# Attention and two expert layers on one core: identity products taken out of the routing, slot probabilities moved into the first expert tile

### What is the reference?

```
logits = x @ w_gate; local_gate = sigmoid(x @ w_local)
for b, s in order:
    fresh_e = argmax(logits[b, s])
    e = fresh_e if s == 0 or local_gate[b, s] < 0.5 else prev_e
    prev_e = e
    p = softmax(logits[b, s])
    out[b, s] = p[e] * (relu(x[b, s] @ w1[e]) @ w2[e])
```

### Which lines change?

The five calls of `warm` and the function itself go. The wait for `ytok_done`, which stood ahead of TensorE's first routing step, now stands ahead of the `val_id` products. The 18 `val_p` products become a function `slot_probs`, called behind `tile_x(0, 1)` inside the first tile. On VectorE `split_we_lo(0, 0)` and `x_lo(0)` come directly behind `tables`; `val_p` and `turn_tab` follow them, and `p_slot` is made inside the first tile, ahead of `split_we_lo(0, 1)`. Since `one_a`, `val_p` and `one_b` now live on until then, they are placed where the high part of the second expert's `w2` will be written.

```
+        val_id = place("work", "val_id", [G, NG, TILES + 1], R32)
+        texp = place("work", "texp", [P, TILES])
+        te_cmp = place("work", "te_cmp", [P, TILES, NE])
+        assert top["work"] <= top["w_exp"] + 32 * K
+        top["work"] = top["w_exp"] + 48 * K
         one_a = place("work", "one_a", [G, NG, TILES])
-        val_id = place("work", "val_id", [G, NG, TILES + 1], R32)
         val_p = place("work", "val_p", [G, NG, 2 * TILES], R32)
         one_b = place("work", "one_b", [G, NG, P], R32)
-        texp = place("work", "texp", [P, TILES])
-        te_cmp = place("work", "te_cmp", [P, TILES, NE])
...
-            def warm(n):
-
-                for _ in range(n):
-                    mm(ps[:, 6, 0:P], ident_r[:, :], ident_r[:, :], start=True, stop=True)
-
-            pe.wait_ge(ytok_done, 3 * NSTEP)
             pe.wait_ge(rt_dve, 1)
...
-            warm(4)
...
-            warm(4)
...
-            warm(6)
...
-            warm(50)
+            pe.wait_ge(ytok_done, 3 * NSTEP)
             for g in range(NG):
...
-            pe.wait_ge(rt_dve, 7)
-            for g in range(NG):
-                last = mm(ps[:, 5, 0:2 * TILES], one_b[:, g, :], val_p[:, g, :], start=(g == 0), stop=(g == NG - 1))
-            last.then_inc(rt_pe, 1)
-            warm(30)
-
             pe.wait_ge(tables, 1)
+
+            def slot_probs():
+
+                pe.wait_ge(rt_dve, 7)
+                for g in range(NG):
+                    last = mm(ps[:, 5, 0:2 * TILES], one_b[:, g, :], val_p[:, g, :], start=(g == 0), stop=(g == NG - 1))
+                last.then_inc(rt_pe, 1)
...
             tile_x(0, 1)
+            slot_probs()
             tile_ht(0)
...
                 if first:
+                    dve.wait_ge(rt_pe, 6)
+                    link(vec.tensor_copy(p_slot[:, :], ps[:, 5, 0:TILES]))
+                    link(vec.tensor_tensor(p_slot[:, :], ps[:, 5, TILES:2 * TILES], p_slot[:, :], ALU.add))
                     split_we_lo(0, 1)
...
+            dve.wait_ge(tables, 1)
             total = nc.vector.value_load(total_tab[0:1, 0:1], min_val=NTOK // P, max_val=TILES)
             split_we_lo(0, 0)
             x_lo(0)
+            link(vec.tensor_tensor(ptok[0:G], ptok[0:G], rsum[0:G], ALU.mult))
...
+            vec.tensor_scalar(turn_tab[:, :], turn_end[:, :], 1.0 / P, float(TILES), ALU.mult, ALU.min).then_inc(turns_known, 1)
             tile_vec(0, lambda: None, first=True)
```

More of the change, by code:

```diff
@@ L1324, in _ @@
             vec.tensor_scalar_add(idx_slot[:, 0:TILES], ps[:, 4, 0:TILES], FAR).then_inc(tables, 1)
[L1326 to L1341, removed]
             def turn_of(t):
@@ L1395, in _ @@
             x_lo(0)
+            link(vec.tensor_tensor(ptok[0:G], ptok[0:G], rsum[0:G], ALU.mult))
+            link(vec.tensor_copy(ptok_hi[0:G], ptok[0:G]))
+            link(vec.tensor_tensor(ptok_lo[0:G], ptok[0:G], ptok_hi[0:G].bitcast(F32), ALU.subtract))
+            vec.tensor_tensor(val_p[:, :, 0:TILES], one_a[:, :, :], last_axis(ptok_hi[0:G, 0, :].bitcast(F32), TILES), ALU.mult)
+            vec.tensor_tensor(val_p[:, :, TILES:2 * TILES], one_a[:, :, :], last_axis(ptok_lo[0:G, 0, :], TILES),
+                              ALU.mult).then_inc(rt_dve, 1)
+            link(vec.tensor_tensor(by_turn_e[:, :, :], by_turn[:, :, :], mid_axis(room_cum[:, :], NE), ALU.mult))
+            link(vec.tensor_reduce(turn_end[:, :], by_turn_e[:, :, :], AX.X, ALU.add))
+            link(vec.tensor_scalar(late[:, :], ids, last_used[:, 0:1], float(TILES * P), ALU.is_ge, ALU.mult))
+            link(vec.tensor_tensor(turn_end[:, :], turn_end[:, :], late[:, :], ALU.add))
+            vec.tensor_scalar(turn_tab[:, :], turn_end[:, :], 1.0 / P, float(TILES), ALU.mult, ALU.min).then_inc(turns_known, 1)
             tile_vec(0, lambda: None, first=True)
```

### What does the profiler show before the change?

One profiled execution on the slowest core, in us unless ns is written; L12 is line 12 of the kernel. 1 busy time (PEld: TensorE's weight loads), 2 busy tenths in 40 slices (PEclk: granted clock), 3 DMA queues, 4 the chain that ended last, 5 costly groups with the idle time before them and its releaser, 6 DMA issues.

```text
span 809.3 us, 13256 instructions
## 1 busy us (share of the span) xinstructions
PE 776.0 (96%) x4105; PEld 681.3 (84%) x4106; DVE 467.6 (58%) x794; ACT 350.1 (43%) x673; POOL 156.7 (19%) x179
## 2 busy tenths in 40 slices
PE   5999999999999999999999988999999999999994
PEld 4787878876899999999999978878888878888883
DVE  7678787876686848577583736342221664444261
ACT  4676776766743426171532301042212654343250
POOL 3244445453200000000010000111211212122121
PEclk9999999999999999999999995599999999999998
DMA  5556666451000010101001012682100167161000
GB/s 171 184 185 202 197 206 196 136 173 40 24 0 1 1 40 1 40 1 40 1 1 39 1 78 105 218 312 95 52 26 31 39 214 267 46 227 37 15 26 9
DMA packets 42326, 74.38 MB, mean 92 GB/s; under 512 B 9334, under 2 KB 19734, under 8 KB 42276
## 3 DMA queue, kind: packets, MB, share of 16 engines
q1 hardware_dynamic: 38676, 64.30, 23.7%
q0 software_dynamic: 3600, 9.44, 3.2%
HBM read 65.30 MB, written 10.56 MB: 94 GB/s over the span
## 4 chain that ended last, share of the span: by engine, by line
PE 91%; DVE 5%; ACT 2%; issue 1%; ACTq 0%; POOL 0%; DVEq 0%; POOLq 0%
PE ps L678 20%; PE ps L679 19%; PE ps L680 19%; PE ps L631 12%; PE ps L609 4%; PE ps L610 3%; PE ps L584 3%; PE ps L802 2%; PE ps L731 2%; PE ps L668 2%; PE ps L587 1%; DVE sig L1196 1%; PE ps L773 1%; ACT we_hi L982 1%; PE ps L758 0%
## 5 line engine op out<-in xcount | busy, mean ns | idle before, releaser
L631 PE MATMUL ps<-pT,v_sb 128*128 128x320 f32 (+4 forms) x448 | 113.2, 376 | 0.0
L631 PEld LDWEIGHTS ps<-pT,v_sb 128*128 128x128 f32 (+1 forms) x448 | 76.9, 194 | 19.6 <-issue 8.6
L678 PE MATMUL ps<-we_hi,hT_hi 128*128 x176 | 73.3, 417 | 1.3 <-DVE o_sb L1373 1.3
L678 PE MATMUL ps<-we_hi,xgT_hi 128*128 x176 | 70.6, 401 | 2.2 <-DVE xgT_lo L1358 2.2
L679 PE MATMUL ps<-we_lo,xgT_hi 128*128 x176 | 70.2, 399 | 0.0
L680 PE MATMUL ps<-we_hi,xgT_lo 128*128 x176 | 70.1, 398 | 0.0
L679 PE MATMUL ps<-we_lo,hT_hi 128*128 x176 | 69.4, 394 | 0.0
L680 PE MATMUL ps<-we_hi,hT_lo 128*128 x176 | 69.3, 394 | 0.0
L1008 ACT ACTIVATE hT_hi<-ps 128x512 fp32r<-128x512 f32 x44 | 26.2, 599 | 97.2 <-PE ps L802 51.1
L678 PE MATMUL ps<-ksq_hi,wm_hi 128*128 128x384 f32 x192 | 65.7, 342 | 0.9 <-DVE yT L1206 0.9
L678 PE MATMUL ps<-xm_k_hi,wm_hi 128*128 128x384 f32 x192 | 64.8, 338 | 1.7 <-DVE ksq L1177 1.7
(11 more groups left out here) (200 smaller groups left out, 1699.3 us busy)
## 6 DMA issues: line engine op xcount, KB each, us to landing
we_raw<-w SPq DMA_DIRECT2D x12, 2048.0 KB, 9.1
qk_raw<-qkT SPq DMA_DIRECT2D x32, 576.0 KB, 3.8
v_sb<-v SPq DMA_DIRECT2D x16, 320.0 KB, 5.2
inv<-inv_scratch SPq DMA_DIRECT2D x32, 144.0 KB, 4.4
y_scratch<-ytok SPq DMA_DIRECT2D x6, 768.0 KB, 3.4
wm_raw<-w_k SPq DMA_DIRECT2D x8, 256.0 KB, 4.9
wm_raw<-w_v SPq DMA_DIRECT2D x8, 256.0 KB, 5.5
wm_raw<-w_r SPq DMA_DIRECT2D x4, 256.0 KB, 5.1
```

Of the source, the lines that this page charges most:

```text
L631: last = mm(ps[:, OUTB + half, q0 - 256 * half:q1 - 256 * half], v_sb[0:rows, j % 2, c, cols], pT[0:rows, i % 2, at + q0:at + q1], start=( ...
L678: mm(dst, a_hi, b_hi, start=(k == 0), stop=False)
```

### What were the times without the change?

| | |
|---|---|
| median of 3 runs | 810.57 us (810.52 to 811.26) |
| the profiled execution's own time | 811.15 us |
| its span, first to last instruction | 809.3 us |
| TensorE busy with products | 776.0 us, 96% |
| VectorE busy | 467.6 us, 58% |
| ScalarE busy | 350.1 us, 43% |
| GpSimd busy | 156.7 us, 19% |
| mean granted TensorE clock | 0.97 of full speed |

### Did it help?

Faster: a run takes 1.1% less time than it did.

| | before | after |
|---|---|---|
| median | 810.8 us (810.52 to 811.26, 4 runs) | 801.42 us (800.92 to 802.92, 4 runs) |
| ratio | | 0.9887, 95% interval 0.987 to 0.9904 |
| profiled execution, its own time | 811.15 us | 801.8 us |
| its span | 809.3 us | 800.0 us |

By the ratio of the medians the change is 9.2 us faster. The forecast was 800.5 us, between 799.2 and 803.0. Run again beside the last two experiments, on another chip than the first eight experiments, the change measured 801.22 us, a ratio of 0.9879 (0.9864 to 0.9895).

What follows compares the result with a forecast made beforehand. TensorE's program order and VectorE's chain behind it were taken to set the tiles' start. The terms -11.0 (earlier first product), +0.5 (inside tile 0) and +0.4 (clock) gave -10.1 us: median 800.5 us, range 799.2 to 803.0.

Steps and rivals of the forecast that it cites:

- What bounds the kernel: In the routing, PE's program order and VectorE's chain, not data, set the tiles' start; from tile 0 on PE bounds.
- Step 1, carry: In the routing, carry's product no longer waits behind four identity products: a gain of 0.27 us, between 0 and 0.35.
- Step 3, tables: In the routing, the val_id products end at 499.7 instead of 503.7, so tables come 4.0 us earlier.
- Step 4, gather: Ahead of tile 0, gathers issued at 500.9, both landed by 505.8; transposes run 504.3 to 505.4, at worst to 506.9.
- Step 5, high part of the rows: On ScalarE, free at 505.0 and first reading a number from a table: runs from 506.0 to 506.6.
- Steps 6 and 7: On VectorE, w1's low half 502.2 to 506.8, low part of rows from 506.73; tile 0's first product at 507.74.
- Step 2, the start of the high half of w1: On ScalarE, starts at 501.09, 0.27 us sooner, lasts 3.90 us and ends at 505.0.
- What is added inside tile 0: The moved val_p products take 2.0 us, partly covered by PE's idle time: +0.5 us, ends 0.3 and 1.15.
- The second weight load: Issued at 505.8, landed at 514.9, wanted by ScalarE at 517.0: hidden, with 2 us to spare.
- The clock: Rises 4.3 us behind tile 0's first product instead of 3.5, costing +0.4 us, ends 0 and 0.8.
- The forecast's own sign of being wrong: Around tile 0's start, the forecast counts as wrong if the clock reads 0.50 past 514.
- The rivals: Late w2 load 7%; late clock 7%; tables no sooner 4%; slower, clock kept low without identity products 3%; no effect 1%.

Runs made afterwards that it cites:

- the last two experiments: e9 and e10, measured beside a repeat of the unaltered change, which took 801.22 us.
- the first eight experiments: e1 to e8, the follow-up runs measured in earlier sessions; medians from 798.74 to 805.97 us.
- e1: Kernel before with only the 94 identity products taken out, val_p, p_slot and the w1 split in old order; 805.61 us.
- e2: The change with the group of 50 identity products put back ahead of the val_id products; 803.81 us.
- e3: The change with the group of 30 identity products put back ahead of tile 0's transposes; 803.26 us.
- e7: The change with the first expert's number written in, so its w1 loads as soon as the last rows are stored; 798.74 us, one run.
- e9: The change with 20 identity products put back behind the product of the counts, where TensorE idles; 799.45 us.
- e6: The change with the 18 val_p products made twice, the first time into an unread bank; 805.97 us, one run.
- e8: The change with val_p and its 18 products moved ahead of tile 0's transposes, p_slot behind the low part of tile 0's rows; 801.09 us.
- e4: The change with 10 identity products of 512 columns behind the val_id products and 8 behind tile 0's transposes; 799.92 us.
- e10: The change with both the 20 identity products of e9 and the 512-column products of e4; 798.49 us.

### Why was the prediction right?

*What bounds the kernel*: right. The program order of TensorE and, behind it, that of VectorE set the start of the tiles (e1, e2, e3).

*Step 1, carry*: 0.37 us where 0.27 were forecast. TensorE began `carry`'s product at 483.94, 5.01 us behind the first read of the logits, against 5.38 before. *Step 3, tables*: `idx_slot` at 19.69 instead of 23.70, 4.0 us as forecast. *Step 4, gather*: transposes at 24.20 on that scale, 503.1; forecast 504.3, which is 24.3 behind 480.04. *Step 5, high part of the rows*: wrong, at no cost. A microsecond was set aside between the end of ScalarE's high half and `x_hi`, for reading a number from a table. In the change `x_hi` began at 505.08, right at the end of the high half; the w1 chain ended last all the same. *Steps 6 and 7*: VectorE began 1.09 us behind ScalarE, and the first product 1.00 us behind the low part of the rows, both as read.

*Step 2, the start of the high half of w1*: the step that was wrong in its mechanism. It was put at 501.09, as the old time less the 0.27 us of step 1, which assumes a load of unchanged length. The load was issued 0.39 us sooner, but took 9.25 us to ScalarE instead of 7.84. The 1.4 us, less the 0.1 that the load was issued sooner than forecast, are all of the gap in R (9.72 for 11.0). By e7 and e9 the cause is an instruction packet that came to lie inside the load once the 64 identity products ahead of the `val_id` products were gone; in e9, 20 of them put back moved it out and L fell to 7.99. The forecast had counted the removed instructions as time on TensorE and not as bytes that are fetched. Its worst end of 10.2 for this term did not hold.

*What is added inside tile 0*: forecast +0.5 with ends of 0.3 and 1.15; measured +0.33 (e6, e8). The lower end was right: `tile_h(1)` began at 519.60, with no idle time behind the eight transposes of 518.75, so the two table reads between them held nothing up.

*The second weight load*: right. It was issued at 504.68, and ScalarE began its split at 517.98 without a wait for SyncE. VectorE had `p_slot` done in between at no cost:

```profile
517.98 3.90 ACT L977 ACTIVATE we_hi<-we_raw 128x1024 fp32r<-128x1024 f32 x4
...
518.95 0.18 DVE L1362 COPY p_slot<-ps 128x25 f32<-128x25 f32 x1
...
519.38 4.63 DVE L1330 TENSOR_TENSOR we_lo<-we_raw,we_hi 128x1024 fp32r<-128x1024 f32 x4
```

*The clock*: the mechanism was right, the size off. Forecast a rise 4.3 us behind the first product, measured 6.1, outside the ends of 3.5 and 5.05; it cost 1.19 us instead of 0.4. Two stretches of 1 us, 0.50 up to 514 and 0.98 behind it:

```profile
513.00:514.00 1.00, 1.00 (x3) 0.75 (x3) 0.00 (x0) 0.00 (x0) 0.00 (x0) 0.50 0.17 64
514.00:515.00 1.00, 1.00 (x6) 0.78 (x5) 0.00 (x0) 0.00 (x0) 0.00 (x0) 0.98 0.00 0
```

The forecast's own sign of being wrong, a clock of 0.50 past 514, stood on its edge: the rise was at 514.0. Two rises in one trace were too few to bound it: over the eleven profiles without wide products it lay 3.5 to 6.2 us behind the first product. The 14 products of the Trainium skill's page ("TensorE: Matmul & The Clock Gate", Part 1), with the estimate of 1.2 us, are what this profile had: 6.1 us hold 14 products of 0.43 us. Before has only one profile, with the earliest rise of the eleven. The mean granted clock of its executions runs from 0.969 to 0.971, a spread as wide as the change's 0.975 to 0.977. So the rise probably moves in before as well, and a forecast of the median would have done better with 0 for this term; R and X alone give -9.4.

*The sum*: -9.3 in the spans against -10.1. Two terms were 1.3 and 0.8 us too good, one 0.2 too bad, and the profile after happened to enter the routing 1.1 us sooner. Without that the profiled execution would have taken 802.9, the edge of the range; that it came out at 801.8 was luck. The medians (810.8 to 801.42, and 811.21 to 801.22 in the last session) put the change at 9.4 and 10.0 us, near the 9.4 of R and X.

*The rivals*: none came as such, though the clock rose later than the forecast's ends. The advice of the Trainium skill ("TensorE: Matmul & The Clock Gate", section "Why this matters for your kernels") against an idle TensorE was no reason against this change: the 128-column products kept TensorE busy and the clock low. In e4, where wide products fill the waits, following it took 2.8 us off H.

### What carries over to other kernels?

When a wait of an engine is filled with dummy work, look at the granted clock under it: here 94 products of 128 columns kept no clock up and cost 6 us, while 18 of 512 columns in waits of the same stretch were followed by the higher clock and took 1.6 us (e9 to e10) to 2.8 us (the change to e4) off H. When instructions are taken out ahead of a load on the critical path, look in the DMA queues for where the instruction packets go; one packet inside a load cost 1.3 to 1.4 us. And split a gain by stages from a common mark in both traces before comparing it with the forecast, since terms of opposite sign hid one another here.

### What did the runs show of the hardware that I had not expected?

- With a single instruction packet of 0.02 MB inside a 2 MB load, the load was in use 1.1 to 1.9 us later (L 9.2 to 9.7 in eight profiles with it, 7.8 to 8.1 in five without); in the change its last five packets came one at a time.
- TensorE at 1.2 GHz stayed there through 10.94 us of gapless 128-column products and rose behind ten products of 512 columns with the same stationary operand in e4, and during such ten in e10.
- The clock also fell with PE never idle: in e6 after 4.5 us of 50- and 128-column products that followed dense ones, seen in one profile.
- The clock's rise came 3.5 to 6.2 us behind the start of dense products in runs of nearly the same kernel, and H ran from 7.3 to 8.5 us with it.
